# Turning the attention output of batches 1 to 3 by DMA transposes instead of TensorE transposes

## What was changed

For batches 1 to 3 `lr_turn` is no longer called. ScalarE splits each of the six blocks of `x_nat` into two planes of 2-byte halves (`act_y_planes`, in slots 13, 15, 16, 18, 19 and 21 of the batch before), the sync queue issues a DMA transpose of each (`turn_y_planes`), and `act_lr_x` puts the halves together in `x_t` from the turned planes instead of copying a PSUM bank. The planes lie in `stage`, the buffer for weights, which is unused in that time. TensorE waits no more for the last attention output before the low rank product. Batch 0 keeps the TensorE transposes.

```diff
+        thirds = [stage[i // 4][:, HALF * (i % 4):HALF * (i % 4 + 1)].bitcast(U16) for i in range(4 * LR_HALF)]
+        y_planes, turned_y = ([thirds[2 * LR_HALF * (i // LR_HALF) + i % LR_HALF + at] for i in range(2 * LR_HALF)]
+                              for at in (0, LR_HALF))
...
         def pe_lr(pe, b, half, m):
             L = 2 * LR_HALF * b + LR_HALF * half + m
-            X, Y = lr_banks(b, half, m)
-            if half == 0 and m == 0:
-                pe.wait_ge(S["y_done"], UNITS * (b + 1))
-            else:
+            if half or m:
                 pe.wait_ge(S["u_done"], L)
-            lr_turn(pe, b, half, m)
+            if first_batch(b):
+                lr_turn(pe, b, half, m)
...
         def act_lr_x(act, b, half, m):
...
+            wait(act, S["u_done"], L - 1)
+            if first_batch(b):
+                if half == 0:
+                    act.wait_ge(S["first_turned"], m + 1)
+                else:
+                    act.wait_ge(S["lr_ready"], L + 1)
+                X, Y = lr_banks(b, half, m)
+                nc.scalar.activation(x_t[i][:], X[:, 0:HALF], ACT.Copy).then_inc(S["x_t_done"], 1)
             else:
-                act.wait_ge(S["lr_ready"], L + 1)
-            X, Y = lr_banks(b, half, m)
-            wait(act, S["u_done"], L - 1)
-            nc.scalar.activation(x_t[i][:], X[:, 0:HALF], ACT.Copy).then_inc(S["x_t_done"], 1)
+                j = LR_HALF * half + m
+                act.wait_ge(S[f"y_planes_in{j}"], 16 * b)
+                words = x_t[i][:].bitcast(U16).rearrange("p (x w) -> p w x", w=2)
+                nc.scalar.activation(words, turned_y[j].rearrange("p (w x) -> p w x", w=2), ACT.Copy
+                                     ).then_inc(S["x_t_done"], 1)
+
+        def act_y_planes(act, b, half, m):
+            j = LR_HALF * half + m
+            last_pair = (P * (m + 1) - 1) // PAIR_DIM
+            act.wait_ge(S["y_done"], UNITS * b + 2 * last_pair + half + 1)
+            act.wait_ge(S["partL_done"], PARTS * EARLY)
+            words = x_nat[:, CPH * half:CPH * (half + 1), P * m:P * (m + 1)].bitcast(U16)
+            nc.scalar.activation(y_planes[j].rearrange("p (w c x) -> p w c x", w=2, c=CPH),
+                                 words.rearrange("p c (x w) -> p w c x", w=2), ACT.Copy
+                                 ).then_inc(S["y_planes_done"], 1)
+
+        def turn_y_planes(sp, b, i):
+            half, m = Y_PLANES[i]
+            j = LR_HALF * half + m
+            sp.wait_ge(S["y_planes_done"], 2 * LR_HALF * (b - 1) + i + 1)
+            if not (isinstance(b, int) and b == 1):
+                sp.wait_ge(S["x_t_done"], 2 * LR_HALF * (b - 1) + j + 1)
+            sp.dma_start_transpose(turned_y[j].rearrange("p (x d) -> p x d", d=P), y_planes[j]
+                                   ).then_inc(S[f"y_planes_in{j}"], 16)
...
+        Y_PLANES = ((0, 0), (1, 0), (0, 1), (1, 1), (0, 2), (1, 2))
+        Y_PLANE_SLOTS = (13, 15, 16, 18, 19, 21)
...
                 if s >= LR_SLOT:
                     act_lr_x(act, nxt, 0, s - LR_SLOT)
                     act_lr_hi(act, nxt, 0, s - LR_SLOT)
+                if s in Y_PLANE_SLOTS:
+                    act_y_planes(act, nxt, *Y_PLANES[Y_PLANE_SLOTS.index(s)])
...
                     for u in range(AHEAD):
                         load_unit(sp, after, u)
                         load_v(sp, after, u)
+                for i in range(2 * LR_HALF):
+                    turn_y_planes(sp, nxt, i)
```

More of the change, by code:

```diff
@@ L137, in mixer_kernel @@
 xf_in0 xf_in1 xf_in2 xH_done xL_done xr_in0 xr_in1 xt_ready planes_done planes_in0 planes_in1 x_td_done
+            y_planes_done y_planes_in0 y_planes_in1 y_planes_in2 y_planes_in3 y_planes_in4 y_planes_in5
             th_ready turns_done whole_done r1_done r2_done angle_done sin_done abs_done cos_done zp_done
@@ L736, in act_lr_x @@
             i = (LR_HALF * half + m) % 2
-            if first_batch(b) and half == 0:
-                act.wait_ge(S["first_turned"], m + 1)
-            else:
-                act.wait_ge(S["lr_ready"], L + 1)
-            X, Y = lr_banks(b, half, m)
-            wait(act, S["u_done"], L - 1)
-            nc.scalar.activation(x_t[i][:], X[:, 0:HALF], ACT.Copy).then_inc(S["x_t_done"], 1)
+            wait(act, S["u_done"], L - 1)
[6 more added lines that the diff above has]
+                nc.scalar.activation(x_t[i][:], X[:, 0:HALF], ACT.Copy).then_inc(S["x_t_done"], 1)
+            else:
+                j = LR_HALF * half + m
[20 more added lines that the diff above has]
+                                   ).then_inc(S[f"y_planes_in{j}"], 16)
         def dve_lr(dve, b, half, m):
@@ L748, in dve_lr @@
             dve.wait_ge(S["x_t_done"], L + 1)
-            if first_batch(b) and half == 0:
-                dve.wait_ge(S["lr_ready"], L + 1)
+            dve.wait_ge(S["lr_ready"], L + 1)
             X, Y = lr_banks(b, half, m)
```

## The computation

```python
def reference(q, k, v, alpha, U, V, w_ch1, w_ch2, w_theta, w_tok_r, w_tok_i, w_ch):
    # attention: batch 4, 8 heads, 768 tokens, head size 48, all f32
    for t in range(768):
        state = alpha[:, :, t, :, None] * state + einsum('bhd,bhe->bhde', k[:, :, t], v[:, :, t])
        y[:, :, t] = einsum('bhd,bhde->bhe', q[:, :, t], state)
    x = y.transpose(0, 2, 1, 3).reshape(4, 768, 384)
    # low rank over the tokens (rank 32), then a two layer network over the channels
    u = x + (x.transpose(0, 2, 1) @ U @ V).transpose(0, 2, 1)
    x = u + relu(u @ w_ch1) @ w_ch2                  # 384 -> 1536 -> 384
    # second stage, over channels and tokens
    theta = x @ w_theta
    u = x + w_tok_r @ (x * cos(theta)) + w_tok_i @ (x * sin(theta))
    return u + relu(u @ w_ch)
```

## Baseline

| | before |
|---|---|
| median of 3 runs | 645.95 us |
| profiled execution, own time | 646.6 us |
| its span in the trace | 644.9 us |
| PE busy | 635.4 us (99%) |
| DVE busy | 342.0 us (53%) |
| ACT busy | 282.3 us (44%) |
| POOL busy | 258.8 us (40%) |
| granted TensorE clock | 1.0 of full speed |

### One profiled run, no edit

One profiled execution on the slowest core, in us unless ns is written; L12 is line 12 of the kernel. 1 busy time (PEld: TensorE's weight loads), 2 busy tenths in 40 slices (PEclk: granted clock), 3 DMA queues, 4 the chain that ended last, 5 costly groups with the idle time before them and its releaser, 6 DMA issues.

```text
span 644.9 us, 15289 instructions
## 1 busy us (share of the span) xinstructions
PE 635.4 (99%) x6254; PEld 612.2 (95%) x6254; DVE 342.0 (53%) x561; ACT 282.3 (44%) x572; POOL 258.8 (40%) x262
## 2 busy tenths in 40 slices
PE   9889999999999999999999999999999999999998
PEld 5778999999999999999999999999999999999997
DVE  7958774345555246555233177648954655453112
ACT  5865544334444333544333355446653545442000
POOL 6757852123333122432211566355644525432110
DMA  8475203007103007101001715024333242320202
GB/s 319 148 306 217 96 27 107 2 0 269 49 4 131 1 1 268 48 4 39 1 1 49 246 61 172 26 96 85 102 87 100 49 120 59 92 67 34 74 0 74
DMA packets 47444, 58.50 MB, mean 91 GB/s; under 512 B 16784, under 2 KB 40848, under 8 KB 47376
## 3 DMA queue, kind: packets, MB, share of 16 engines
q1 hardware_dynamic: 47376, 57.54, 27.7%
HBM read 44.55 MB, written 9.44 MB: 84 GB/s over the span
## 4 chain that ended last, share of the span: by engine, by line
PE 97%; DVE 1%; issue 1%; ACT 1%; POOL 0%; DVEq 0%; ACTq 0%
PE banks L781 24%; PE banks L1228 23%; PE banks L811 23%; PE banks L1292 6%; PE banks L1113 6%; PE banks L411 4%; PE banks L472 2%; PE banks L540 2%; PE banks L532 2%; PE banks L1622 1%; PE banks L726 1%; PE banks L671 1%; DVE tail L360 1%; PE banks L731 1%; PE banks L691 0%
## 5 line engine op out<-in xcount | busy, mean ns | idle before, releaser
L795 DVE SCALAR_TENSOR_TENSOR hidL<-banks,hidH 128x384 fp32r<-128x384 f32 x96 | 53.3, 556 | 104.4 <-ACT hidH L791 104.1
L781 PE MATMUL banks<-uH,w1H 128*128 128x384 f32 x288 | 100.5, 349 | 0.3 <-POOL w2L L237 0.3
L811 PE MATMUL banks<-hidH,w2H 128*128 128x384 f32 x288 | 96.7, 336 | 1.0 <-DVE u_t L753 0.5
L781 PE MATMUL banks<-uL,w1H 128*128 128x384 f32 x288 | 96.6, 336 | 0.0
L781 PE MATMUL banks<-uH,w1L 128*128 128x384 f32 x288 | 96.6, 335 | 0.0
L811 PE MATMUL banks<-hidH,w2L 128*128 128x384 f32 x288 | 96.5, 335 | 0.0
L811 PE MATMUL banks<-hidL,w2H 128*128 128x384 f32 x288 | 96.2, 334 | 0.0
L791 ACT ACTIVATE hidH<-banks 128x384 fp32r<-128x384 f32 x96 | 47.1, 490 | 77.4 <-PE banks L781 77.4
L397 POOL TENSOR_TENSOR k_end<-qka_sb,tail 112x384 f32<-112x384 f32 x32 | 30.7, 960 | 68.7 <-DVE tail L360 67.7
L781 PEld LDWEIGHTS banks<-uH,w1H 128*128 128x128 f32 x288 | 54.1, 188 | 2.5 <-POOL w2L L237 0.6
L811 PEld LDWEIGHTS banks<-hidH,w2H 128*128 128x128 f32 x288 | 54.0, 188 | 2.3 <-issue 1.7
(11 more groups left out here) (152 smaller groups left out, 1584.9 us busy)
## 6 DMA issues: line engine op xcount, KB each, us to landing
qka_sb<-qka SPq DMA_DIRECT2D x28, 582.5 KB, 6.6
v_sb<-v_nat SPq DMA_DIRECT2D x32, 144.0 KB, 6.2
stage<-w SPq DMA_DIRECT2D x6, 768.0 KB, 5.2
x_dram<-u_t SPq DMA_DIRECT2D x8, 576.0 KB, 3.5
x_f<-x_dram SPq DMA_DIRECT2D x24, 192.0 KB, 2.9
stage<-x_dram SPq DMA_DIRECT2D x8, 576.0 KB, 4.1
out_t<-stage SPq DMA_DIRECT2D x24, 192.0 KB, 1.9
stage<-tok_r_t SPq DMA_DIRECT2D x3, 768.0 KB, 4.3
```

The source lines that it names most:

```text
L781: last = nc.tensor.matmul(ps[:, 0:HALF], w[:, f, P * k:P * (k + 1)], x[half][:, k, :], start=(k == 0 and i == 0), stop=(k == DM_TILES - 1 ...
L795: nc.vector.scalar_tensor_tensor(hidL[s % 2][:], hid_ps[s % 2][:, 0:HALF], 0.0, hidH[s % 2][:].bitcast(F32), ALU.max, ALU.subtract).then_i ...
L811: last = nc.tensor.matmul(acc[m][:, 0:HALF], w[:, f, P * m:P * (m + 1)], x[s % 2][:], start=(f == 0 and i == 0), stop=(f == F_TILES - 1 an ...
```

## Measured

The kernel now needs 1.0% less time.

The changed kernel takes 640.19 us, the median of 4 runs (639.61 to 640.30), against 646.22 us for the kernel before, also the median of 4 runs (645.86 to 646.92). Between the medians 6.0 us, or 0.9%, went away. The recorded ratio is 0.9897, with a 95% interval of 0.9885 to 0.9909. It is an estimate of its own and not the quotient of the two medians (0.9907), here and in the experiments; its interval stands for a gain of 5.9 to 7.4 us.

A forecast was written before the change was run, and what follows sets the result against it. TensorE's own stream, busy 99% of the span at full clock, was taken as the bound. Removing 18 x 0.33 = 5.9 us, with the added ScalarE and DMA work hidden, gave 640.2 us, range 639.3 to 643.0 us.

The forecast's parts named there:

- What bounds the stretch: From 318 to 352 us the waits hold only PE, so what leaves TensorE's stream shortens the kernel by its full length.
- The size: Three transposes for each of six blocks in three batches leave TensorE's stream: 18 x 0.33 = 5.9 us.
- Where the work went: Splits and joins add 18 x (0.83 + 0.34) = 21 us on ScalarE, an engine busy 44% of the time.
- The tightest slot: Slot 21: ScalarE needs 3.4 us in 3.3 us; next hidden copy maybe 0.1 us late, PE has about 2 us of products.
- The way to the other side: Transposes queue behind loads; PE waits some 2.5 us in each of three batches, giving 647.5 us; chance of slower 0.05.

## Afterwards

### Why the prediction was right

The kernel became 6.0 us faster (646.22 to 640.19 us, ratio 0.9897, 0.9885 to 0.9909) because 54 TensorE transposes of three batches left a stream of TensorE that is all but never idle there: from 90 to 352 us it waited 0.2 us in all, before and after. The forecast was 640.2 us. The sum that it rests on gives 640.05 us from the 645.95 us that were known, and 640.3 us from the 646.22 us measured beside the change; the difference is smaller than the spread of the runs.

- **What bounds the stretch.** It was said that TensorE's own stream sets the end, so that what leaves it shortens the kernel by its full length. That held. In kernels where plain DMA copies stand in for the DMA transposes, the change took 640.23 us. With the TensorE transposes put back and the rest of the change kept, it took 646.70 us, ratio 0.9999 (0.9990 to 1.0009) to the kernel before. With half of the blocks turned on TensorE it took 643.78 us, 3.0 us under the kernel before on the same chip (646.79).
- **The size.** The sum was 18 x 0.33 = 5.9 us, from what a triple of transposes holds in the chain of waits. The trace of after shows 0.17 us between the w2 and the next w1 products instead of 0.51 us, which is 18 x 0.34 = 6.1 us. From the first turn to the token stage the two traces differ by 6.2 us. The interval of the ratio, 5.9 to 7.4 us, holds all three. The profile gives each transpose a duration of 272 ns; 54 times that is 14.7 us, far too much, since neighbouring matmuls overlap. A triple holds the stream for 0.33 us, or 0.11 us each. The Trainium skill, "TensorE: Matmul & The Clock Gate", Part 4 (PE-mode transpose), gives about 275 ns for a 128x128 bf16 transpose within a kernel and puts most of it down to access latency. The 272 ns recorded here for f32 agree with that figure; what a transpose adds to this full stream is 0.11 us, and Part 4 gives no number for that. With and without the transposes the granted clock was 1.0 in these stretches. The page also says that the full clock doesn't engage for transposes; they stand among other products here, so no run here shows it.
- **Where the work went.** It was said that 21 us more on ScalarE cost nothing. That held: ScalarE's busy time grew by 21.2 us (282.3 to 303.5). A kernel without any turn of these batches, and without the added work, took 640.45 us, where the change with plain DMA copies took 640.23 us on the same chip. The join of the planes was sized at 0.83 us, from the split in the token stage, and measured 1.08 us: 18 x 0.25 = 4.5 us more than reckoned by summed durations. That the busy time grew by 21.2 us all the same is luck: neighbouring ScalarE instructions overlap by about 0.1 us (a hidden copy ends at 225.77 + 0.49 = 226.26 us, and the join behind it starts at 226.15), which busy time counts once. By an estimate from these rows that is some 4 us for the 36 splits and joins, about as much as the join was priced too low.
- **The tightest slot.** In slot 21 ScalarE gets a hidden copy, a join, the high part of `u_t` and a split. The next hidden copy was reckoned to be 0.1 us late, with about 2 us of other products in hand for TensorE. It was some 0.2 us late, and 2.0 us were left. ScalarE in time order after (start us, us, engine, line, operation; in brackets the idle time before):

```profile
225.77 0.49 ACT L818 ACTIVATE hidH<-banks 128x384 fp32r<-128x384 f32 x1 [1.09 <-PE banks L808]
226.15 1.07 ACT L751 ACTIVATE x_t<-stage 128x768 uint16<-128x768 uint16 x1
228.15 0.53 ACT L785 ACTIVATE uH<-u_t 128x384 fp32r<-128x384 f32 x1 [0.92 <-DVE u_t L780]
228.58 0.83 ACT L760 ACTIVATE stage<-x_nat 128x768 uint16<-128x768 uint16 x1
229.31 0.47 ACT L818 ACTIVATE hidH<-banks 128x384 fp32r<-128x384 f32 x1
```

and the DVE and TensorE pieces behind it, from the time order of VectorE and the chain of waits:

```profile
229.82 0.56 DVE L822 SCALAR_TENSOR_TENSOR hidL<-banks,hidH 128x384 fp32r<-128x384 f32 x1 [0.58 <-ACT hidH L818]
```
```profile
227.47 1.57 PE banks L808 x9
229.04 1.56 PE banks L838 x9
230.60 0.17 PE banks L733
230.77 1.57 PE banks L808 x9
232.34 1.56 PE banks L838 x9
```

  The w1 products (L808) that the second hidden copy reads end at about 229.04 us. The copy starts at 229.31 us, with no idle time before it, since ScalarE was still splitting planes; the hidden copy of the slot before starts 0.04 us behind its products, so this one is 0.2 us late. VectorE has the low part ready at 229.82 + 0.56 = 230.38 us, and the w2 products (L838) that need it start at 232.34 us. So 2.0 us of margin are left behind the lateness.
- **The way to the other side.** The feared case was that transposes queue behind loads, planes or hidden copies come late, and TensorE waits some 2.5 us in each batch; no row stood behind the 2.5 us. Late landings did come: one transpose, issued right behind four loads, took 6.6 us instead of 2.8. But it was needed only some 24 us later. The block with the least time, split in slot 19 from 216.54 us, had its transpose issued at 217.6 us, landed after 2.8 us, and its join started at 232.77 us, some 12 us later.
- **The wait that went with the transposes.** In the changed kernel TensorE waits no more for the last attention output. The forecast gave that no price. With this wait alone put back the kernel took 640.62 us, ratio 0.9900 (0.9884 to 0.9917), and the trace has no gap where the wait stands, so it costs nothing that can be seen.

### What to carry to other kernels

Where one engine's chain has neither a gap nor a foreign piece over a stretch, price an instruction that leaves it by the distance between the starts of its neighbours, not by its duration: here 0.11 us against 272 ns. Then see whether the engine that takes over the work has room in its tightest slot, and how long before its use each result is ready; even 21 us more busy time elsewhere for 6 us of TensorE was a good trade here, because it stayed within that margin. And compare two traces between milestones that enclose the change, since single executions here differ by up to about 1 us in parts that the edit didn't touch.

### What the runs showed of the hardware

- Joining planes costs more than splitting them: 1080 ns against 841 ns on ScalarE for the same 128x768 elements of 2 bytes. The join writes with a step of two elements and reads in one run, the split reads with the step and writes in one run. Both took longer than the copy of the same data as 128x384 f32 words from PSUM (492 ns). That the write with a step is the cause was not tested. The token stage of the same kernel joins planes of this size on VectorE instead, with a median of 608 ns (L1181); whether that would serve here was not tried.
- Three f32 transposes of 128x128 in a row held a full TensorE stream for 0.33 us, 0.11 us each, while the profile gives each a duration of 272 ns.
- A DMA transpose of a 192 KB plane pair lands in 2.8 us and a plain copy in 2.2 us (medians). The change adds 18 transposes and 61843 - 47444 = 14399 packets, some 800 for each. The same change with plain copies adds 38227 - 35636 = 2591 packets, some 144 for each copy. The Trainium skill, "Advanced Engine Details and Errata", X-Bar Transpose (TRN2), says that transposing DMAs are as fast as regular ones. At this size the traces show 0.6 us more for the transpose. The kernel's time doesn't show it.
